# Second feed-forward of a fused attention kernel: seven block products with shared sums, in a row, and low parts on VectorE

**Profiler page.** The page is one execution under the profiler, slowest core; times in us unless marked ns, Lnnn a source line. Parts: engine busy times, 40 slices in busy tenths (PEclk is TensorE's granted clock), DMA queues, the critical chain, the costliest instruction groups (busy, mean ns, idle before and its releaser), DMA issues.

```text
span 793.4 us, 12003 instructions
## 1 busy us (share of the span) xinstructions
PE 769.0 (97%) x4114; PEld 675.7 (85%) x4114; DVE 616.0 (78%) x935; ACT 552.9 (70%) x1076; POOL 388.3 (49%) x398
## 2 busy tenths in 40 slices
PE   7999999999999999999999999899899998999997
PEld 7899999999988788888888888678788887888885
DVE  5898898898887999998877999975666656555452
ACT  5788898898898788787665886655555445454442
POOL 3345565565583621222222255446866666456633
PEclk9999999999999999999999999999999999999999
DMA  7486686665532430000000011001111223213002
GB/s 174 97 197 160 150 193 151 159 160 122 135 79 78 148 107 26 1 1 0 1 1 0 1 54 53 28 27 53 54 54 53 86 74 105 82 54 106 29 27 79
DMA packets 68557, 62.70 MB, mean 79 GB/s; under 512 B 30705, under 2 KB 54801, under 8 KB 68497
## 3 DMA queue, kind: packets, MB, share of 16 engines
q1 hardware_dynamic: 68352, 61.91, 29.2%
q10 hardware_dynamic: 144, 0.03, 0.0%
HBM read 37.78 MB, written 3.19 MB: 52 GB/s over the span
## 4 chain that ended last, share of the span: by engine, by line
PE 71%; DVE 14%; ACT 6%; POOL 5%; issue 3%; DMA 0%; SPq 0%; DVEq 0%; POOLq 0%; ACTq 0%
PE h_ps L1656 11%; PE y_ps L1621 11%; PE h_ps L1603 11%; PE y_ps L1677 8%; PE s_ps L1523 7%; PE pt_ps L1534 7%; PE pv_ps L1557 7%; PE h_ps L1677 5%; DVE f_a L1338 2%; POOL wo_lo L791 1%; DVE f_bc L1340 1%; DVE f_t L1342 1%; POOL g_lo L796 1%; DVE f_bc L1315 1%; DVE h_sb L1384 1%
## 5 line engine op out<-in xcount | busy, mean ns | idle before, releaser
L749 POOL TENSOR_TENSOR g_lo<-f_t,g_hi 128x512 fp32r<-128x512 f32 x48 | 62.5, 1303 | 175.6 <-ACT g_hi L940 175.6
L796 POOL TENSOR_TENSOR g_lo<-h_sb,g_hi 128x384 fp32r<-128x384 f32 x64 | 68.0, 1063 | 99.6 <-ACT g_hi L1079 99.6
L1234 DVE TENSOR_TENSOR pt_lo<-pt_ps,pt_hi 128x384 fp32r<-128x384 f32 x192 | 98.1, 552 | 22.8 <-ACT pt_hi L862 21.6
L862 ACT ACTIVATE pt_hi<-pt_ps 128x384 fp32r<-128x384 f32 x192 | 83.7, 489 | 24.8 <-PE pt_ps L1534 24.5
L1221 DVE TENSOR_REDUCE nmax<-s_ps 128x1 f32<-128x768 f32 x96 | 90.7, 945 | 1.6 <-PE s_ps L1523 1.6
L855 ACT ACTIVATE probs<-s_ps,nmax 128x768 f32<-128x768 f32 x96 | 86.9, 905 | 3.1 <-DVE nmax L1221 3.1
L1534 PE MATMUL pt_ps<-ident,probs 128*128 128x128 f32 x576 | 79.9, 275 | 2.3 <-DVE pt_lo L1234 1.4
L1621 PE MATMUL y_ps<-g_hi,w_hi 128*128 128x512 f32 x192 | 75.5, 393 | 3.1 <-POOL g_lo L749 2.8
L1621 PE MATMUL y_ps<-g_hi,w_lo 128*128 128x512 f32 x192 | 74.9, 390 | 0.0
L1621 PE MATMUL y_ps<-g_lo,w_hi 128*128 128x512 f32 x192 | 74.9, 390 | 0.0
L1603 PE MATMUL h_ps<-x_lo,w_hi 128*128 128x512 f32 x192 | 74.8, 389 | 0.0
(11 more groups left out here) (207 smaller groups left out, 2189.4 us busy)
## 6 DMA issues: line engine op xcount, KB each, us to landing
raw<-in_moe_w_in_dram SPq DMA_DIRECT2D x16, 512.0 KB, 4.7
wo_raw<-in_moe_w_out_dram SPq DMA_DIRECT2D x16, 512.0 KB, 3.7
ka<-qk_b SPq DMA_DIRECT2D x31, 192.0 KB, 3.6
w_raw<-in_moe_w_in_dram SPq DMA_DIRECT2D x16, 256.0 KB, 3.7
w_raw<-in_moe_w_out_dram SPq DMA_DIRECT2D x16, 256.0 KB, 4.5
raw_qk<-in_q_dram SPq DMA_DIRECT2D x16, 192.0 KB, 4.0
raw_qk<-in_k_dram SPq DMA_DIRECT2D x16, 192.0 KB, 4.5
qa<-qk_lo SPq DMA_DIRECT2D x16, 192.0 KB, 3.9
```

Of the source, the lines that this page charges most:

```text
L796: pool.tensor_tensor(g2_lo[q % 2][:, gi, :], h_sb[gi][:, :], g2_hi[q % 2][:, gi, :].bitcast(F32), ALU.subtract).then_inc(g2_lo_done, 1)
L862: act.activation(pt_hi[k // HT % 2][:, HT * h:HT * h + HT, tq * P:(tq + 1) * P], pt_ps[h][:, 0:HALF].rearrange("p (c q) -> p c q", c=HT), ...
L1234: dve.tensor_tensor(pt_lo[k // HT % 2][at], pt_ps[h][:, 0:HALF].rearrange("p (c q) -> p c q", c=HT), pt_hi[k // HT % 2][at].bitcast(F32), ...
```

**Old kernel.**

| | before |
|---|---|
| median of 3 runs | 796.25 us (794.83 to 796.75) |
| profiled execution | 795.36 us, span 793.4 us |
| TensorE matmul busy | 769.0 us (97%) |
| VectorE busy | 616.0 us (78%) |
| ScalarE busy | 552.9 us (70%) |
| GpSimd busy | 388.3 us (49%) |
| share of the span of TensorE in the chain that ended last | 71% |
| granted TensorE clock, mean | 0.998 |

**Task.**

```python
def _moe2_ref(x, w_in, w_out):          # x: 1536 x 512, w_in: 512 x 2048, w_out: 2048 x 512
    h = x @ w_in
    g = h - np.tanh(h)
    return (g @ w_out).astype(np.float32)
```

**Modification.** The seven products take the form with shared sums (Winograd's): four sums of weight blocks and four of input blocks, where the later ones are built from the earlier. TensorE runs all seven products of a quad in one row, alternating between the two banks, whose roles swap from quad to quad, and then the 36 output matmuls of the quad before. The products of quad 0 run in one row ahead of the last three outputs of the first feed-forward. ScalarE copies two results from PSUM for each quad (three before), VectorE makes five combinations (six before). VectorE takes over from GpSimd the low parts of the output weights, the sums of the second half's inputs, and the four low parts of inputs that GpSimd made; GpSimd keeps the weight sums and the low parts of the hidden tiles. ScalarE's and VectorE's orders within a quad change with that.

```diff
-        PRODUCTS = [1, 4, 2, 7, 5, 3, 6]
+        PRODUCTS = [1, 6, 2, 7, 5, 4, 3]
+        W_AT = {1: 0, 2: D2, 4: UP, 5: UP + D2, 7: 2 * UP, 6: 2 * UP + D2, 3: 3 * UP}
...
-        X_LOWS_POOL = [(0, 5), (0, 2), (0, 3), (0, 6)]
-        X_LOWS_DVE = [(0, 4), (0, 1), (0, 7), (1, 1), (1, 4), (1, 7), (1, 3), (1, 5), (1, 6), (1, 2)]
-        X_SUMS_DVE = [(0, 4), (0, 6), (0, 3), (0, 1), (0, 7)]
-        X_SUMS_POOL = [(1, 1), (1, 4), (1, 7), (1, 3), (1, 6)]
...
-        DVE_X_AT = {23: (0, 4), 39: (0, 1), 40: (0, 7)}
-        POOL_X_AT = {37: (0, 5), 38: (0, 2), 41: (0, 3), 43: (0, 6)}
-        POOL_WS_AT, ACT_WS_AT = {39: 0, 42: 1}, {42: 0, 44: 1}
-        DVE_WS_AT = {42: (0, 0), 43: (0, 1)}
-        X1_SUMS_IN = {1: (1, 4), 2: (7, 3), 3: (6,)}
-        X1_HIGHS_IN = {2: (2, 5, 1), 3: (4, 7), 4: (3, 6)}
-        X1_LOWS_IN = {3: (1,), 4: (4, 7), 5: (3, 5), 6: (6,), 7: (2,)}
...
+        X_SUM_ORDER = [(0, 5), (0, 7), (0, 6), (0, 4), (1, 5), (1, 7), (1, 6), (1, 4)]
+        ACT_X_AT = {21: (0, 1), 22: (0, 2), 36: (0, 5), 37: (0, 7), 38: (0, 3), 39: (0, 6), 40: (0, 4)}
+        DVE_X_AT = {23: (0, 1), 24: (0, 2), 38: (0, 5), 39: (0, 7), 40: (0, 3), 41: (0, 6), 42: (0, 4)}
+        DVE_XS_AT = {36: (0, 6), 37: (0, 4)}
+        POOL_WS_AT = {39: ((0, 0), (0, 1)), 40: ((0, 2), (0, 3)), 41: ((1, 0),), 42: ((1, 1),), 43: ((1, 2),), 44: ((1, 3),)}
+        ACT_WH_AT = {41: (0, 0), 42: (0, 1), 45: (1, 0)}
+        DVE_WL_AT = {43: (0, 0), 44: (0, 1)}
+        X1_SUMS_IN = {1: (5, 7), 2: (6, 4)}
+        X1_HIGHS_IN = {1: (5,), 2: (7, 6), 3: (4, 3), 4: (1, 2)}
+        X1_LOWS_IN = {3: (5, 7), 4: (6, 4), 5: (3, 1), 6: (2,)}
...
+        BANKS = [h_ps[i][:, 0:TH] for i in range(2)]
...
+                a11, a12, a21, a22 = (land[:, 2 * j:2 * j + 2, i * P:(i + 1) * P] for i in range(2) for j in range(2))
+                s1, s3, s2, s4 = (sums[:, at:at + D2].rearrange("p (t f) -> p t f", t=2)
+                                  for at in (UP + D2, 2 * UP, 2 * UP + D2, 3 * UP))
+                if part == 0:
+                    pool.wait_ge(raw_in[q % 2], 16 * (q // 2 + 1))
+                    if q >= 2:
+                        pool.wait_ge(m_done, 7 * (q - 1) + 2)
+                    else:
+                        wait_output(pool, N1 - NF + (3, 6)[q])
+                elif part >= 2:
+                    pool.wait_ge(ws_done, 4 * q + (1, 3)[part - 2])
+                out_, a, b, op = ((s1, a21, a22, ALU.add), (s3, a11, a21, ALU.subtract),
+                                  (s2, s1, a11, ALU.subtract), (s4, a12, s2, ALU.subtract))[part]
+                pool.tensor_tensor(out_, a, b, op).then_inc(ws_done, 1)
...
-                g2_low(q, 0)
-                g2_low(q, 1)
-                if q > 0:
-                    out_low(q)
-                g2_low(q, 2)
-                if q + 2 < QUADS:
-                    weight_sums(q + 2)
-                g2_low(q, 3)
-                for name in X1_SUMS_IN.get(q, ()):
-                    x_sum(name)
+                if 2 <= q + 1 < QUADS:
+                    for part in range(4):
+                        weight_sum(q + 1, part)
+                for gi in range(4):
+                    g2_low(q, gi)
...
+            def keep_p1(q):
+
+                act.wait_ge(m_done, 7 * q + 1)
+                if q >= 1:
+                    act.wait_ge(c_done, 5 * (q - 1) + 2)
+                act.activation(p1_sb[:, :], BANKS[q % 2], ACT.Copy).then_inc(m_copied, 1)
+
+            def keep_c11(q):
+
+                act.wait_ge(m_done, 7 * q + 3)
+                if q >= 1:
+                    act.wait_ge(g2_lo_done, 4 * (q - 1) + 1)
+                act.activation(h_sb[0][:, :], BANKS[q % 2], ACT.Copy).then_inc(m_copied, 1)
...
+                a, b = {5: (b12, b11), 7: (b22, b12), 6: (b22, X_SUMS[p][5]), 4: (X_SUMS[p][6], b21)}[name]
+                dve.tensor_tensor(X_SUMS[p][name], a, b, ALU.subtract).then_inc(xs_dve, 1)
...
+            def u2(q):
+
+                dve.wait_ge(m_done, 7 * q + 2)
+                dve.wait_ge(m_copied, 2 * q + 1)
+                dve.tensor_tensor(u2_sb[:, :], p1_sb[:, :], BANKS[1 - q % 2], ALU.add).then_inc(c_done, 1)
+
+            def u3(q):
+
+                dve.wait_ge(m_done, 7 * q + 4)
+                dve.tensor_tensor(u3_sb[:, :], p1_sb[:, :], BANKS[1 - q % 2], ALU.add).then_inc(c_done, 1)
+
+            def c22(q):
+
+                dve.wait_ge(m_done, 7 * q + 5)
+                dve.wait_ge(c_done, 5 * q + 2)
+                before_hidden(q, 1)
+                dve.tensor_tensor(h_sb[1][:, :], u3_sb[:, :], BANKS[q % 2], ALU.add).then_inc(c_done, 1)
+
+            def c21(q):
+
+                dve.wait_ge(m_done, 7 * q + 6)
+                before_hidden(q, 2)
+                dve.tensor_tensor(h_sb[2][:, :], u3_sb[:, :], BANKS[1 - q % 2], ALU.subtract).then_inc(c_done, 1)
+
+            def c12(q):
+
+                dve.wait_ge(m_done, 7 * q + 7)
+                before_hidden(q, 3)
+                dve.tensor_tensor(h_sb[3][:, :], u2_sb[:, :], BANKS[q % 2], ALU.add).then_inc(c_done, 1)
...
+                if n == N1 - 2:
+                    u2(0)
...
+                if n == N1 - 2:
+                    u3(0)
+                    c22(0)
...
             for q in range(QUADS):
-                dve.wait_ge(m_done, 7 * q + 3)
-                dve.wait_ge(m_copied, 3 * q + 2)
-                dve.tensor_tensor(v_sb[:, :], m_sb[0][:, :], m_x, ALU.subtract)
-                before_hidden(q, 0)
-                dve.tensor_tensor(h_sb[0][:, :], m_x, m_sb[1][:, :], ALU.subtract).then_inc(c_done, 1)
-                if q + 1 < QUADS:
+                if q > 0:
+                    out_low(q - 1)
+                    u2(q)
+                    for name in X1_SUMS_IN.get(q, ())[:1]:
+                        x_sum(1, name)
+                    for name in X1_LOWS_IN.get(q, ())[:1]:
+                        x_low_part(1, name)
+                    u3(q)
+                    c22(q)
+                    sub(q, 0)
+                c21(q)
+                c12(q)
+                if q == 0:
+                    weight_lows(1, 0)
+                    weight_lows(1, 1)
+                    sub(0, 0)
+                for gi in range(1, 4):
+                    sub(q, gi)
+                if 2 <= q + 1 < QUADS:
                     weight_lows(q + 1, 0)
-                dve.wait_ge(m_done, 7 * q + 5)
-                dve.tensor_tensor(u_sb[:, :], m_sb[0][:, :], m_x, ALU.subtract).then_inc(c_done, 1)
-                dve.wait_ge(c_done, 5 * q + 2)
-                before_hidden(q, 1)
-                dve.tensor_tensor(h_sb[1][:, :], u_sb[:, :], m_y, ALU.subtract).then_inc(c_done, 1)
-                sub(q, 0)
+                    weight_lows(q + 1, 1)
+                for name in X1_SUMS_IN.get(q, ())[1:]:
+                    x_sum(1, name)
+                for name in X1_LOWS_IN.get(q, ())[1:]:
+                    x_low_part(1, name)
                 if q == 0:
                     x2_raw(2, 1)
-                if q + 1 < QUADS:
-                    weight_lows(q + 1, 1)
-                dve.wait_ge(m_done, 7 * q + 6)
-                dve.wait_ge(m_copied, 3 * q + 3)
-                before_hidden(q, 2)
-                dve.tensor_tensor(h_sb[2][:, :], m_sb[2][:, :], m_y, ALU.add).then_inc(c_done, 1)
-                sub(q, 1)
-                if q == 0:
                     x2_raw(2, 3)
-                dve.wait_ge(m_done, 7 * q + 7)
-                before_hidden(q, 3)
-                dve.tensor_tensor(h_sb[3][:, :], v_sb[:, :], m_y, ALU.add).then_inc(c_done, 1)
-                sub(q, 2)
-                sub(q, 3)
-                for name in X1_LOWS_IN.get(q, ()):
-                    x_low_part(1, name)
                 if q == PER:
                     for c in (1, 3, 5):
                         copy_out(0, c)
+            out_low(QUADS - 1)
...
                 if i == 0:
-                    pe.wait_ge(wi_lo_done, 2 * q + 2)
+                    pe.wait_ge(wi_lo_done, 3 * q + 1)
                     if q == 0:
                         pe.wait_ge(g_done, N1 - 3)
                     else:
-                        pe.wait_ge(m_copied, 3 * q)
-                        pe.wait_ge(c_done, 5 * (q - 1) + 2)
+                        pe.wait_ge(c_done, 5 * (q - 1) + 4)
                 elif i == 1:
+                    pe.wait_ge(wi_lo_done, 3 * q + 3)
                     if q == 0:
                         pe.wait_ge(g_done, N1 - 2)
                     else:
                         pe.wait_ge(c_done, 5 * q)
                 elif i == 2:
-                    pe.wait_ge(m_copied, 3 * q + 1)
-                elif i == 3:
-                    pe.wait_ge(m_copied, 3 * q + 2)
+                    pe.wait_ge(m_copied, 2 * q + 1)
+                elif i == 4:
+                    pe.wait_ge(m_copied, 2 * q + 2)
                 else:
-                    pe.wait_ge(c_done, 5 * q + (1, 3, 4)[i - 4])
+                    pe.wait_ge(c_done, 5 * q + {3: 1, 5: 2, 6: 3}[i])
```

(63 more changed lines are left out.)

205 lines of the change are left out of this document (84 added, 121 removed).

**Estimate beforehand.** The prediction took TensorE to bound the second feed-forward. From 796.25 us it subtracted 8 us of waits and added 3 us of new waits: 791.25 us, predicted as 791.2 us, range 785.5 to 799.0 us.

**Effect.** Faster: a run takes 2.8% less time than it did.

The kernel after took 773.52 us (median of 4 runs, 772.19 to 774.04) beside 795.66 us for the kernel before on the same chip: ratio 0.9718, 95% interval 0.9699 to 0.9737, so 22.1 us less. The profiled execution's span fell from 793.4 to 771.4 us.

What follows compares the result with a forecast made beforehand.

Steps and rivals of the forecast that it cites:

- 8 us of waits: TensorE from 540 us on: of 9.5 us of waits for weights, kept results and GpSimd's low parts, about 8 us go.
- 3 us of new waits: Change of layers: quad 0's evictions queue behind tile 46, with tile 47 behind them; new waits about 3 us in all.
- Steady quads keep their time: Second feed-forward: TensorE keeps all 42 and 36 matmuls a quad without waits, so quads stay at 15.86 us.
- The waits to be won begin at 540 us: TensorE's waits counted from 540 us on: 3.5 + 2.5 + 2.0 + 1.5 = 9.5 us.
- Three more low parts on VectorE: Change of layers: three low parts of 768 columns, about 1.4 us each, 4.2 us, partly hidden; in full in the slower case.
- slices 20 to 25: Part of VectorE's busy profile at the change of layers, read as 8 to 9 tenths busy before the three low parts.
- The output weights' low part leaves GpSimd's queue: Second feed-forward: named with the 36-matmul block, some 8 us for each hidden tile, as grounds for the 8 us won.
- Fewer sums on the other engines are off the path: Steady quads of the second feed-forward: fewer sums on the other engines do not shorten the quads, which TensorE bounds.

**Why the prediction was wrong.**

It forecast 791.2 us, a range of 785.5 to 799.0 us, and had the direction right; the time was 773.5 us. **The main cause of the 22 us is that the seven products run in a row and all 36 output matmuls, 8.2 us of TensorE's work, lie behind them and over all that the other engines do between two quads; the new form and VectorE's making of the output weights' low part let that row run.** Before, this work had to stand between the products and the operations that free their banks, and TensorE waited for it: 11.1 us in long waits from 556 us on, and 8.8 us more than after in intervals each too long by at most 0.25 us, from short waits, from changes of size and, for about 1.6 us, from the lower clock level behind its last long wait. The work between the last product of a quad and the end of the next quad's weight parts on VectorE is a chain of about 7 us (689.79 to 696.85 us in the kernel after), which only such a block covers. With the outputs split so that only 18 of them (4.1 us) followed the last product, the kernel took 807.0 us; with all 36 put back in four blocks of nine between the products and nothing else changed, 892.3 us. With the other engines' queues arranged for that mixed order, and the rest of the change kept, it was 791.3 us, so the row and its queues are worth about 18 us of the 22. No single part did it: the new form in the mixed order with GpSimd making the output weights' low part as before took 795.1 us, which is the time before, and the new order with the old form 829.4 us.

Set against the terms of the forecast: 8 us of waits were to go from 540 us on and 11.1 us went; nothing was forecast for the short excesses and 8.8 us went; nothing for the waits between 490 and 530 us and 5.4 us went; 3 us of new waits were forecast there and 2.9 us came. That makes 22.4 us.

Point by point:

- *Steady quads keep their time, 15.86 us, since no wait was listed in them.* This step failed. They took 15.51 us after. With the weights' whole preparation left out and the products and outputs still mixed a quad took 15.71 us, so six more changes between matmuls of 384 and 512 columns cost 0.20 us. The other 0.15 to 0.17 us was a wait of TensorE for the output weights' low part on GpSimd, which in one quad ended at 700.81 us, 0.05 us ahead of the first output's start. It was too short for the matmuls' list of waits; the weight loads' list has it, 0.2 us in each of the five quads from 683 to 762 us. Over 15 quads the 0.35 us are 5 us. A list of the matmuls' waits is no proof that a stretch has none; the intervals between the starts show it.
- *Of 9.5 us of waits from 540 us on about 8 go, since a block of 36 outputs gives each low part half a quad.* Right in kind, and a little low: all of them went, 11.1 us when read from the starts of the matmuls. The block does it by itself for the two longest, at 669 and 780 us: with GpSimd making the output weights' low part again and the block kept, neither came back.
- *The waits to be won begin at 540 us.* This failed too. Between 490 and 530 us the kernel before lost 5.8 us, which the forecast left out; only 0.3 us of them is left. The forecast had new waits of 3 us there. One came, 2.7 us at quad 1's copy of its first product, so that term was right, but it was not set against what went. The wait came from the order of ScalarE's and VectorE's queues: with the first evictions of quad 1 moved ahead the kernel took 771.3 us beside 774.2 us for the kernel after on the same chip.
- *Three more low parts on VectorE, 1.4 us each, cost up to 4.2 us at the end of the first layer.* They cost nothing that was measured: with two of them back on GpSimd the kernel took 774.0 us. They took 0.96 us each, and 1.48 us for the two beside GpSimd's weight sums. The forecast read VectorE as 8 to 9 tenths busy in slices 20 to 25 of the kernel before; the digits there are 7, 7, 9, 9, 9, 9 (counted from 0). TensorE kept its pace.
- *The output weights' low part leaves GpSimd's queue.* The forecast saw a shorter queue. The larger effect was on VectorE: with that part back on GpSimd the kernel took 781.1 us, and VectorE's subtraction of 256 columns beside it 2.62 us instead of 1.23 us. In the old order the same move made the kernel slower, 798.3 us.
- *Fewer sums on the other engines are off the path.* Right as far as it goes: the new form in the mixed order changed nothing (795.1 us). What it does is to let the products run in a row. The old form in a row waits 1.2 and 0.6 us a quad: its sixth product needs two operations of VectorE (0.55 us each) on the fifth, its seventh one on the sixth, with no product between to cover them. Together with a shorter wait at the fifth product and with what follows each stall this made 2.8 us a quad (18.29 us from one quad to the next against 15.51 us). In the new form one operation of 0.55 us stands between a product and the next but one, the product between them takes 1.05 us, and no wait was left.

What stays open: which edits removed the waits of the kernel before at the change of layers. Neither the pieces of the weight sums (772.9 us in one piece) nor the input low parts explain them. For 1.5 us of the 5.8 us there is evidence: GpSimd's low part of quad 0's output weights took 2.40 us at 512 us beside a VectorE step of 2.75 us (0.75 us elsewhere), and when VectorE made that part in the kernel before, the wait ahead of quad 0's third product was gone. The longest of them, 2.1 us at 500 us, stands behind two subtractions of 256 columns on VectorE that took 1.49 and 1.51 us beside GpSimd's weight sums, against 0.41 us in the kernel after; that is read from the traces and was not tried. Also not tried is the old form in a row with VectorE making the output weights' low part as well. An estimate from the 2.8 us of stalls inside the row, which were there in both runs of the old form in a row: 773.5 + 15 x 2.8 = 815 us at best.

The Trainium skill, "SBUF — State Buffer", section "SBUF: two separate sides", says that a VectorE instruction with two SBUF inputs and a GpSimd instruction that reads SBUF exclude each other at one pair of ports, and that the one that starts first holds it for the whole instruction. The traces agree: the subtraction of 256 columns took 0.41, 1.23 or 2.62 us as the operation that GpSimd already had under way grew, while VectorE's operations of 384 columns on a PSUM bank kept 0.54 to 0.56 us throughout the second layer. Where the subtraction started 0.1 us ahead of GpSimd's part (the new form in the mixed order, 791.3 us), it kept 0.42 us and GpSimd's part took 1.18 us instead of 1.02 us.

**What to carry to other kernels.**

Where TensorE has two kinds of work, one that feeds a long chain on other engines and one that depends on nothing recent, run the first in a row and put the second behind it in one block, and then compare the length of the chain with that block. Change the queues of the other engines with the order, since a queue made for one order can be 100 us wrong in another; test parts of such a change together before any of them is dropped. Look for lost time in the intervals between matmuls and in the waits of the weight loads as well as in the list of the matmuls' waits.

**What the runs showed of the hardware.**

A matmul of 512 columns followed its neighbour after 0.227 us deep in a block and after 0.231 us on average among the first nine behind the products (6 in 1.39 us against 6 in 1.36 us in the chain of the kernel after); in the kernel before no block was longer than nine. A matmul of 384 columns followed after 0.173 us deep in a block and after 0.178 us on average among the first six behind the outputs. With eight changes a quad instead of two, 27 more of the first kind and 18 more of the second give 0.12 + 0.08 us, which is the 0.20 us that the six changes cost.

An operation of VectorE between two SBUF tiles can take six times its own time beside GpSimd (0.41 to 2.62 us), which makes GpSimd's work part of VectorE's chain even where GpSimd itself is idle half of the span. Which of the two starts first decides which of them is late.

A wait of TensorE can cost more than itself: behind the 2.1 us at 778 us in the kernel before, the granted clock was 0.5 from 781.4 to 784.8 us, where matmuls of 512 columns followed each other after 0.43 us. It does not always come: behind the 2.7 us up to 528.9 us the kernel after kept the full clock in one execution (773.15 us) and had 3.4 us at 0.5 in another (774.15 us).
